# Attention with its side work in other slots and the value product in two bursts a head

### Which function is being tuned?

```python
def _attn_ref(q, k, v, proj):            # 16 heads of 768 x 64
    q_bits = (q @ proj > 0); k_bits = (k @ proj > 0)     # 6 bits, made into a bucket
    mask = q_bucket[..., :, None] == k_bucket[..., None, :]
    scores = np.where(mask, scale * (q @ k.T), -1e9)
    scores = scores - scores.max(-1, keepdims=True)
    attn = np.exp(scores)
    return (attn / (attn.sum(-1, keepdims=True) + 1e-9)) @ v
def reference(...):
    x = heads laid side by side          # 1536 tokens x 512
    h = np.maximum(np.maximum(x @ w1, x @ w2), x @ w3)   # 768 wide
    y = (h @ w_out)
    h2 = y @ w_in                        # 2048 wide
    return gate(h2) @ moe2_w_out         # gate: h, 0 or (h+1)^2/4
```

### What was edited?

The constants: the normalisations run four slots behind the scores where they ran three behind, and the value product comes in bursts of three chunks (after slots 2 and 5 of a head) where it came in bursts of two (after slots 1, 3 and 5). The eviction of a head's sums goes from ScalarE to VectorE; the rounding of the pair's sums from Pool to ScalarE. The statistics, the subtractions on Pool, the bit products on TensorE, the bit operations on VectorE and the key operations on ScalarE take other slots.

```diff
-    LAG_NORM, LAG_T, LAG_PV, LAG_OUT = GROUP, TILES, 2 * TILES, 3 * TILES
-    BURST = 2
+    LAG_NORM, LAG_T, LAG_PV, LAG_OUT = GROUP + 1, TILES, 2 * TILES, 3 * TILES
+    BURST = 3
...  Pool
-        def split_out(pair, s):
+        def split_low(pair):
...
-            if s == 3:
-                pool.wait_ge(evicted, 4 * pair - 4)
-                gate(2)
-                nc.gpsimd.tensor_copy(high, x_sum[:, :]).then_inc(x_high_ready, 1)
...
+                if begun or s >= LAG_NORM:
+                    normalise(pair, s, not begun and s == LAG_NORM)
                 if i == 0 and more:
                     cut_queries(h + 1, 1 - n)
-                if i == 3 and more:
-                    cut_keys(h + 1, 1 - n, SLOTS * pair + (s - LAG_NORM) if begun or n else None)
-                if begun or s >= LAG_NORM:
-                    normalise(pair, s, not begun and s == LAG_NORM)
-                if begun >= 2:
-                    split_out(pair, s)
+                if i == GROUP and more:
+                    cut_keys(h + 1, 1 - n, SLOTS * pair + (s - LAG_NORM + 1) if begun or n else None)
+                if begun >= 2 and s == GROUP:
+                    split_low(pair)
...  ScalarE
+        def round_x(pair):
+
+            act.wait_ge(evicted, 4 * pair - 4)
+            high_of(x_high[:, bass.ds(pair - 2, 1), :].rearrange("p a q -> p (a q)"),
+                    x_sum[:, :]).then_inc(x_high_ready, 1)
...
-                if i == TILES - 2 and not last:
+                if i == GROUP and not last:
                     scale_keys(pair + 1, n)
...
-                if i == 2 and not (last and n == 1):
+                if i == 1 and not (last and n == 1):
                     round_keys(2 * pair + n + 1, 1 - n)
-                if i == 0 and SLOTS * begun + s >= LAG_OUT:
-                    for j in two:
-                        evict(pair, s, j, begun)
+                if begun >= 2 and s == 2:
+                    round_x(pair)
...  VectorE
+        def evict(pair, s, j, begun):
...
+            nc.vector.tensor_copy(x_sum[own, j * HALF:(j + 1) * HALF],
+                                  bank[held_in, 6 + head % 2, 0:HALF]).then_inc(evicted, 1)
...
-                if s % GROUP == 0 and (begun or s):
+                if i == 0 and SLOTS * begun + s >= LAG_OUT:
+                    for j in two:
+                        evict(pair, s, j, begun)
+                if s % GROUP == 1 and (begun or s > 1):
                     statistics(pair, s)
-                if i == 2 and more:
+                if i == 3 and more:
                     take_bits(h + 1, 1 - n)
...  TensorE
-                if i == 1 and not (last and n == 1):
+                if i == 2 and not (last and n == 1):
                     sum_bits(h + 1, 1 - n, pair + n, begun >= 2 or (begun == 1 and n == 1))
```

More of the change, by code:

```diff
@@ L391, in normalise @@
                                     ALU.mult, ALU.add).then_inc(normalised, 1)
-        def split_out(pair, s):
+        def split_low(pair):
             at_x = (slice(None), bass.ds(pair - 2, 1), slice(None))
-            high = x_high[at_x].rearrange("p a q -> p (a q)")
-            if s == 3:
-                pool.wait_ge(evicted, 4 * pair - 4)
-                gate(2)
-                nc.gpsimd.tensor_copy(high, x_sum[:, :]).then_inc(x_high_ready, 1)
[L401 to L404, removed]
+            pool.wait_ge(x_high_ready, pair - 1)
+            nc.gpsimd.tensor_tensor(x_low[at_x].rearrange("p a q -> p (a q)"), x_sum[:, :],
+                                    x_high[at_x].rearrange("p a q -> p (a q)").bitcast(F32),
+                                    ALU.subtract).then_inc(x_low_ready, 1)
         def slots(pair, begun, last):
@@ L670, in statistics @@
         def statistics(pair, s):
-            done = (s - GROUP) % SLOTS
+            done = (s - LAG_NORM) % SLOTS
             cols = slice(done, done + GROUP)
             count = (SLOTS // GROUP) * pair + s // GROUP
-            dve.wait_ge(max_ready, SLOTS * pair + s)
+            dve.wait_ge(max_ready, SLOTS * pair + s - 1)
             nc.vector.tensor_scalar(row_alone[:, cols], minus_max[:, cols], MASKED, ALONE,
@@ L679, in statistics @@
                                     ALU.is_ge, ALU.mult).then_inc(stats_parts, 1)
-            dve.wait_ge(exp_done, SLOTS * pair + s)
+            dve.wait_ge(exp_done, SLOTS * pair + s - 1)
             dve.wait_ge(stats_parts, 3 * count - 1)
@@ L685, in statistics @@
             nc.vector.reciprocal(row_inv[:, cols], row_sum_eps[:, cols]).then_inc(stats_ready, 1)
+        def evict(pair, s, j, begun):
+            head = s // TILES - LAG_OUT // TILES
+            own, held_in = (slice(m * D, m * D + D) for m in (head % 2, j))
+            if j == 0:
+                dve.wait_ge(attended, 2 * pair + (head + 1))
+                if begun >= 2 or head + 2 * begun >= 2:
+                    dve.wait_ge(x_low_ready, pair + (1 if head % 2 == 0 else 0))
+            nc.vector.tensor_copy(x_sum[own, j * HALF:(j + 1) * HALF],
+                                  bank[held_in, 6 + head % 2, 0:HALF]).then_inc(evicted, 1)
         def maximum(pair, s):
@@ L722, in _ @@
             if s == 0:
-                statistics(PAIRS, s)
+                statistics(PAIRS, 1)
             bring_second(PAIRS, s, 4)
```

### Where does the old version spend its time?

How to read it: one execution, slowest core, us unless ns; L and a number is a source line. 1 busy time by engine, 2 the same in 40 slices (tenths; PEclk the granted TensorE clock), 3 DMA queues, 4 the chain that set the end, 5 groups by cost and what they waited for, 6 DMA issues and landing times.

```text
span 725.5 us, 12507 instructions
## 1 busy us (share of the span) xinstructions
PE 707.4 (98%) x3988; PEld 604.9 (83%) x3988; DVE 395.5 (55%) x702; ACT 323.6 (45%) x634; POOL 407.1 (56%) x469
## 2 busy tenths in 40 slices
PE   7799999999999999999999999999999999999997
PEld 5566666666666599999999999989999999999996
DVE  4888888888787425442254444443453235444443
ACT  4678777877887521111244333331111134333332
POOL 3676878878777823423565555444251466455541
PEclk7899999999999999999999999999999999999999
DMA  7224433443332112011122111314201122111202
GB/s 229 81 79 126 140 92 89 126 136 93 89 110 101 56 44 87 22 43 52 67 76 77 58 58 58 130 40 139 83 22 43 52 71 87 58 58 59 80 20 87
DMA packets 25115, 58.30 MB, mean 80 GB/s; under 512 B 3476, under 2 KB 5524, under 8 KB 25096
## 3 DMA queue, kind: packets, MB, share of 16 engines
q1 hardware_dynamic: 23368, 54.92, 25.0%
q10 hardware_dynamic: 1728, 3.15, 1.2%
HBM read 51.40 MB, written 3.15 MB: 75 GB/s over the span
## 4 chain that ended last, share of the span: by engine, by line
PE 80%; DVE 13%; issue 5%; ACT 1%; DMA 0%; SPq 0%; DVEq 0%
PE bank L898 21%; PE bank L900 21%; PE bank L899 21%; PE bank L837 6%; DVE minus_max L690 4%; PE bank L823 4%; DVE pt L667 3%; PE bank L854 3%; DVE k_mask L657 2%; DVE row_alone L676 2%; PE bank L857 2%; PE bank L810 1%; ACT weights L508 1%; DVE row_sum_eps L682 1%; DMA both_raw<-k_t 0%
## 5 line engine op out<-in xcount | busy, mean ns | idle before, releaser
L350 POOL TENSOR_TENSOR gate_cell<-identity 1x1 f32<-1x1 f32 x151 | 30.1, 200 | 258.5 <-PE bank L900 236.5
L690 DVE TENSOR_REDUCE minus_max<-bank 128x1 f32<-128x768 f32 x96 | 91.5, 953 | 35.8 <-PE bank L857 35.3
L440 POOL TENSOR_TENSOR ring_low<-ring_raw,ring_high 128x512 fp32r<-128x512 f32 (+2 forms) x52 | 107.0, 2059 | 4.3
L508 ACT ACTIVATE weights<-bank,minus_max 128x768 f32<-128x768 f32 x96 | 86.6, 902 | 43.5 <-DVE minus_max L690 43.1
L898 PE MATMUL bank<-x_high,ring_high 128*128 x288 | 96.3, 334 | 0.0
L899 PE MATMUL bank<-x_low,ring_high 128*128 x288 | 96.2, 334 | 0.0
L900 PE MATMUL bank<-x_high,ring_low 128*128 x288 | 96.2, 334 | 0.0
L390 POOL TENSOR_SCALAR weights<-weights,row_inv,row_uniform 128x768 f32<-128x768 f32 x96 | 93.3, 978 | 0.0
L823 PE MATMUL bank<-identity,weights 128*128 128x128 f32 x576 | 86.0, 279 | 4.6 <-ACT pt L498 1.7
L900 PE MATMUL bank<-y_high,ring_low 128*128 128x384 f32 x256 | 86.2, 337 | 0.0
L899 PE MATMUL bank<-y_low,ring_high 128*128 128x384 f32 x256 | 86.2, 337 | 0.0
(11 more groups left out here) (94 smaller groups left out, 1348.7 us busy)
## 6 DMA issues: line engine op xcount, KB each, us to landing
ring_raw<-w_up SPq DMA_DIRECT2D x12, 768.0 KB, 4.3
ring_raw<-w_in SPq DMA_DIRECT2D x32, 256.0 KB, 2.7
out_raw<-w_out SPq DMA_DIRECT2D x32, 256.0 KB, 2.6
q_raw<-q_t SPq DMA_DIRECT2D x16, 384.0 KB, 4.3
k_raw<-k_t SPq DMA_DIRECT2D x16, 384.0 KB, 5.6
both_raw<-q_t SPq DMA_DIRECT2D x16, 192.0 KB, 3.2
both_raw<-k_t SPq DMA_DIRECT2D x16, 192.0 KB, 3.4
v_raw<-v_r SPq DMA_DIRECT2D x16, 192.0 KB, 2.4
```

The source lines that it names most:

```text
L440: nc.gpsimd.tensor_tensor(ring_low[n][:, 0:cols], ring_raw[n][:, 0:cols], ring_high[n][:, 0:cols].bitcast(F32), ALU.subtract).then_inc(rin ...
L508: nc.scalar.activation(weights[:, i, :].rearrange("p (j k) -> p j k", j=2), bank[:, 2 * (i % 2):2 * (i % 2) + 2, 0:HALF], ACT.Exp, bias=mi ...
L690: nc.vector.tensor_reduce(minus_max[:, s:s + 1], bank[:, 2 * (i % 2):2 * (i % 2) + 2, 0:HALF], AX.XY, ALU.max, negate=True).then_inc(max_r ...
```

### How long did it take before?

| what | before |
|---|---|
| time, median of 3 | 726.01 us |
| profiled execution: own time, span | 727.3 us, 725.5 us |
| PE busy | 707.4 us (98%) |
| DVE busy | 395.5 us (55%) |
| ACT busy | 323.6 us (45%) |
| POOL busy | 407.1 us (56%) |
| 142 to 174 us, of 32.00: PE, DVE, ACT, POOL busy | 31.56, 27.35, 25.77, 26.02 us |

### What was expected?

In-order TensorE, waiting for VectorE's copies, bounds steady attention: 13.5 us of work plus 2.6 us of waits make 16.1 us a head, 1.6 more; some 13 heads give 20 us slower. Predicted 745 us, 731 to 757.

### What happened to the run time?

Change in run time: +3.1%.

| | before | after |
|---|---|---|
| time, median (range) | 726.36 us (725.59 to 727.99) | 749.37 us (746.70 to 749.48) |
| ratio, 95% interval | | 1.0307 (1.0289 to 1.0326) |
| profiled span | 725.5 us | 747.7 us |
| PE busy in attention's steady part, 46 to 238 us (192 us) | 189.18 us | 170.55 us |
| DVE busy there | 158.91 us | 143.27 us |

A forecast was written before the change was run, and what follows sets the result against it.

The forecast's parts named there:

- The hand-over that sets the pace: Steady attention: a transpose's second half starts only after VectorE copies the tile before it; sets the pace where VectorE is late.
- the two waits: TensorE waiting for VectorE in each half of a head: about 1.0 us at the evictions, 1.6 at the bit operations.
- 13.7 us of engine work a head: Steady attention before the change: engine work alone about 13.7 us of the 14.5 us a head takes.
- The third term: First score product after a burst takes 0.55 us, elsewhere 0.35; one burst fewer saves 0.2 us a head: 13.5 us.
- neither ScalarE nor Pool sets the pace: Steady attention: ScalarE and Pool get room from the change, but neither sets the pace there; no size given.
- The way to the other side: VectorE's 2.03 us statistics run freely, side work fits beside the burst: heads near 13.7 us, 716 us; faster: 0.13.

### Why was the prediction right?

**The main cause.** The changed kernel is 23.0 us slower, 749.4 against 726.4 us, because the value product in two bursts of three leaves two slots in a row without a burst, and the side work of VectorE and ScalarE stands exactly there. Shown from both sides: with bursts of two put back, and the bit products behind the first of them, it took 720.5 us, though VectorE and ScalarE kept their work in the places that the change gave them; with bursts of three kept and only the bit work, the evictions and the keys' scaling moved to the slots in which a burst runs, it took 721.6 us. The loss needs both the long burst and the places.

**The hand-over that sets the pace.** The prediction said that a transpose's second half waits for VectorE's copy of the tile before, and that this copy comes late behind side work where no burst fills the time. The trace of the changed kernel shows TensorE waiting for just this copy 24 times, 16.8 us of visible idle time in 192 us, against 0.6 us before.

**The size.** Forecast were 16.1 us a head, 1.6 more than before, over 13 heads: 745 us. Measured were 16.23 us a head (two heads in 32.46 us, from 116.78 to 149.24 us) and 749.4 us. The steps from burst to burst give the two waits. Three slots without a wait are about 4.4 us, an estimate from the run with bursts of two: 1.55 us for the slot behind a burst (139.48 to 141.03) and twice 1.41 us (141.03 to 142.44). In the changed kernel, from a burst's end at 151.33 to the next at 156.79 us are 5.46 us, so about 1.1 us are waited at the evictions (1.0 forecast). From the bit products' end at 143.18 to the burst at 149.24 us are 6.06 us, so about 1.7 us are waited at the bits (1.6 forecast). The prediction's figure of 13.7 us of engine work a head before the change stood without rows; without the two waits the changed head is left with 13.4 us, against the 13.5 us worked out from it. The third term, 0.2 us saved a head because the slower pair of score products comes once less, is there in the chain (two pairs of 0.55 us a head where there were three) and too small to matter.

**What was off.** The prediction said that neither ScalarE nor Pool sets the pace. That holds for the changed kernel, but not one step behind it. The whole wait of 1.7 us was put down to the bit operations, so its size came out right while one part of its cause was missed: moving the bits away brought 13.8 us, not the 21 us expected. Beneath lay ScalarE: the scaling of the keys (0.83 us), which the change puts into slot 3, delays its own copy of the transposes. The changed kernel's trace already has a sign of it, 12 waits of TensorE for that copy, 2.8 us in all. Once bits and evictions stood beside the burst, moving this scaling back one slot took 728.8 to 721.6 us. Pool comes next: with bursts of two, most of TensorE's visible waits for other engines are for its normalisations, 10 of them, 2.1 us in 192 us.

**The way to the other side.** It was that the statistics, stretched to 2.03 us beside a Pool subtraction, would run freely and heads would fall to 13.7 us. The first half came true: the longest of the 32 operations of this line takes 0.18 us in the changed kernel. It did not help, since VectorE's delay had moved to places with less room. Before, a stretch of 1.9 us could stand on the chain once in two heads and the head still took 14.5 us (chain of before):

```profile
143.08 1.94 DVE row_alone L676
```

**What the rest of the change is worth.** All parts but the long bursts and the place of the bit products together gain: 720.5 against 726.1 us. Freer statistics are a likely reason (their longest operation took 1.38 us there, 2.03 us before), but no run took that part alone, and part of the gain lies outside the steady heads (13 heads at 0.35 us less are 4.6 of 5.6 us). This stays open.

The Trainium skill, in "Perfetto Trace Analysis", section "Identifying the Most-Contended Engine", warns that the busy share of matmuls is a poor measure of how near TensorE is to its limit. This case's traces agree: before the change PE showed 189.18 of 192 us busy, with a head at 14.52 us, and with the long bursts undone it showed 188.22 us, with a head at 14.17 us.

### What carries over to other kernels?

In a pipeline whose engines run in order, ask of each piece of side work (work that the pace-setting engine does not need at once) not how busy its engine is, but which long run of instructions of the pace-setting engine hides it: between two hand-overs, add what the helper owes and compare it with what the other engine does meanwhile. Making long bursts fewer and longer moves that cover; side work has to move with it. Two waits that end at the same place hide each other, so taking the larger away gives back only the difference; here that was 13.8 us of 21.

### What did the hardware show beyond that?

Before the change a statistics operation of 128x3 elements on VectorE took 2.03 us: it began at 143.00 us, while Pool (GpSimd) ended one subtraction (141.40 to 143.22) and ran the next (143.19 to 145.00), and it ended 0.03 us after the second. Beside none it took 0.16 to 0.17 us. The Trainium skill, "SBUF — State Buffer", section "SBUF: two separate sides", says that VectorE and GpSimd share a pair of ports under an exclusive lock: of GpSimd and a VectorE operation that needs the pair, whichever starts first holds it for its whole instruction, and the other is blocked. The blocking agrees with these rows. That the one that starts first gets the pair does not show in them, since the second subtraction is listed as starting 0.19 us after the statistics operation and still ran ahead of it.

The first two score products behind the value product take 0.55 us, behind the transposes 0.35 us. The value product uses 64 columns of the array. The Trainium skill, "TensorEngine Tiling (Array Packing)", section "Key Properties", states that a change of tiling mode drains TensorE. The 0.2 us fit that, and no run here tells it from another reason.
